# Expert 0's x from early gathered rows and one-hot products in place of one gather at the end

## The edit

The rows of the first twelve chunks that belong to expert 0 are gathered early, when those twelve are stored; slots without a row stay zero. The three tiles are transposed into four banks, one for each 128 columns of x. The rows of the last six chunks are added there by fp32 products of x in SBUF with 0/1 matrices of 128 tokens by 192 slots (slots 192 to 383), 24 products in all. So that these rows land at slot 192 or behind, expert 0's numbering skips a gap where its first twelve chunks hold fewer than 192 tokens; rows that would pass the capacity wrap into the gap. The stores of the last six chunks come behind the early gather, and the gather of the whole of expert 0 is done after them as before, for the token numbers and gates and for a path with more than 384 slots (left out below). Rows are stored one chunk earlier in the loop. The weight loads and fills behind expert 0's x wait for its split parts in place of its transposes.

```diff
+EARLY, LATE = 12, 192
+SPOTS = WA - LATE
...
-    t[:, T_ID:T_QD] = np.arange(TOKENS, dtype=np.int32).reshape(NCH, C).T.view(np.float32)
+    t[:, T_ID:T_PAST] = np.arange(TOKENS, dtype=np.int32).reshape(NCH, C).T.view(np.float32)
+    t[:, T_PAST:T_SPOT] = slots >= LATE
+    t[:, T_SPOT:T_QD] = np.arange(LATE, WA)
...
+        first_group = [first for first, _ in ROUTED].index(EARLY)
+        early_ps = x_ps[(EARLY + 2) % 2][:, 480:480 + E]
+        first_ps = [bank[0], bank[1], bank[4], bank[6]]
...
-            sp.wait_ge(xs_tr, NA)
+            sp.wait_ge(xs_made, NA)
...
-            stored_at = {c // 3 * 3 + 6 + c % 3: c for c in range(12)}
+            stored_at = {c // 3 * 3 + 5 + c % 3: c for c in range(EARLY)}
...
-            for c in range(len(stored_at), NCH):
-                store_row(c)
-
             def gather(e):
 
-                wait(pool, xs_tr, NA * e)
+                pool.wait_ge(xs_tr, NA * max(e, 1))
                 wait(pool, slots_made, e)
...
+            pool.wait_ge(first_row_made, 1)
+            pool.wait_ge(x_cleared, 3)
+            pool.wait_ge(x_stored, 16 * EARLY)
+            for g in range(NA):
+                pool.indirect_dma_start(
+                    out=x_gat[:, g, :].bitcast(i32), out_offset=None, in_=x_rows[:, :],
+                    in_offset=bass.IndirectOffsetOnAxis(ap=first_row[:, g:g + 1], axis=0),
+                    bounds_check=E * TOKENS - 1, oob_is_err=False).then_inc(x_come[g], 16)
+            for c in range(EARLY, NCH):
+                store_row(c)
             pool.wait_ge(fetch_made, 1)
-            pool.wait_ge(x_cleared, 3)
             pool.wait_ge(x_stored, 16 * NCH)
             gather(0)
...
+            def count_early():
+
+                pe.wait_ge(seen_made, first_group)
+                pe.matmul(early_ps, ones[:, :], seen[:, first_group, :], start=True, stop=True,
+                          skip_group_check=True).then_inc(early_made, 1)
+
+            def turn_first(g):
+
+                pe.wait_ge(x_come[g], 16)
+                for d in range(DC):
+                    last = pe.matmul(first_ps[d][:, g * C:(g + 1) * C], x_gat[:, g, d * TURN:d * TURN + 128], ident[:, :],
+                                     is_transpose=True, start=(g == 0), stop=False, skip_group_check=True)
+                last.then_inc(xs_tr, 1)
+
+            def spread_rows(c, d):
+
+                if d == 0:
+                    pe.wait_ge(spread_made, c - EARLY + 1)
+                return pe.matmul(first_ps[d][:, LATE:WA], x_nat[:, c, d * TURN:d * TURN + 128], spread[:, c - EARLY, :],
+                                 start=False, stop=(c == NCH - 1), skip_group_check=True)
...
                     if n == last + 1:
                         count_before(r)
+                        if last == EARLY:
+                            count_early()
                 if n + 1 < NCH:
                     scores(n + 1)
+            pe.wait_ge(nat_copied, 2 * NCH - 2)
+            turn_first(0)
+            turn_first(1)
             count_before(len(ROUTED) - 2)
             turn_back(NCH - 1)
-            keep_warm(1, bank[0])
+            turn_first(2)
+            for d in range(DC):
+                spread_rows(EARLY, d)
             count_before(len(ROUTED) - 1)
             count_all()
-            keep_warm(5, bank[0])
-            pe.wait_ge(x_stored, 16 * NCH)
-            keep_warm(3, bank[0])
+            for d in range(DC):
+                for c in range(EARLY + 1, NCH):
+                    last = spread_rows(c, d)
+                last.then_inc(first_turned, 1)
 
...
-                pe.wait_ge(x_come[g], 16 * (e + 1))
+                pe.wait_ge(x_come[g], 16 * (e + 2))
...
             pe.wait_ge(counted, 2)
-            for g in range(NA):
-                turn_gathered(0, g)
-
...
-            for g in range(NA):
-                xs_high(0, g)
+            for d in range(DC):
+                act.wait_ge(first_turned, d + 1)
+                act.activation(m_hi[:, d, 0:WA], first_ps[d][:, 0:WA], ACT.Copy).then_inc(first_hi_made, 1)
             act.wait_ge(counted, 1)
             act.wait_ge(x_cleared, 3)
...
                 link(dve.tensor_reduce(l_max[:, first:last], mine[:, first:last, :], AX.X, ALU.add))
-                dve.tensor_copy(row_of[:, first:last], l_max[:, first:last]).then_inc(rows_made, 1)
+                if first < EARLY:
+                    dve.tensor_copy(row_of[:, first:last], l_max[:, first:last]).then_inc(rows_made, 1)
+                    return
+                spread_of(r)
+                link(dve.tensor_scalar(wrap[:, 0, first:last], l_max[:, first:last], wrap_limit[:, 0:1], wrap_by[:, 0:1],
+                                       ALU.is_lt, ALU.mult))
+                link(dve.scalar_tensor_tensor(out=wrap[:, 1, first:last], in0=l_max[:, first:last], scalar=CAP - 0.5,
+                                              in1=wrap[:, 0, first:last], op0=ALU.is_gt, op1=ALU.mult))
+                dve.tensor_tensor(row_of[:, first:last], l_max[:, first:last], wrap[:, 1, first:last], ALU.subtract
+                                  ).then_inc(rows_made, 1)
+
+            def take_early():
+
+                dve.wait_ge(early_made, 1)
+                dve.tensor_tensor(first_valid[:, :], early_ps[:, 0:1].broadcast_to((C, NA + NB)), place_of[:, 0, :], ALU.is_gt)
+                dve.tensor_copy(first_count[:, :], early_ps[:, 0:1]).then_inc(early_taken, 1)
+
+            def keep_early():
+
+                dve.wait_ge(early_taken, 1)
+                link(dve.tensor_scalar(gap[:, 0:1], first_count[:, :], -1.0, float(LATE), ALU.mult, ALU.add))
+                link(dve.tensor_scalar(gap[:, 1:2], gap[:, 0:1], 0.0, None, ALU.max))
+                dve.tensor_tensor(first_kept[:, :], first_valid[:, :], table[:, T_PAST:T_SPOT], ALU.max)
+                dve.tensor_scalar(wrap_limit[:, :], gap[:, 1:2], float(CAP), None, ALU.add)
+                dve.scalar_tensor_tensor(out=first_fetched[:, :], in0=first_valid[:, 0:NA], scalar=float(-NO_ROW),
+                                         in1=place_of[:, 0, 0:NA], op0=ALU.mult, op1=ALU.add)
+                dve.tensor_scalar(wrap_by[:, :], first_count[:, :], -1.0, float(CAP), ALU.mult, ALU.add)
+                link(dve.tensor_tensor(seen[0:1, first_group, 0:1], seen[0:1, first_group, 0:1], gap[0:1, 1:2], ALU.add))
+                dve.tensor_scalar(first_row[:, :], first_fetched[:, :], float(NO_ROW), None, ALU.add
+                                  ).then_inc(first_row_made, 1)
+                dve.tensor_scalar(first_over[:, :], place_of[:, 0, :], wrap_by[:, 0:1], None, ALU.add)
+
+            def spread_of(r):
+
+                first, last = ROUTED[r]
+                for c in range(first, last):
+                    dve.tensor_scalar(spread[:, c - EARLY, :], table[:, T_SPOT:T_QD], l_max[:, c:c + 1], None, ALU.is_equal
+                                      ).then_inc(spread_made, 1)
...
                     if n == last + 1:
+                        if last == EARLY:
+                            take_early()
                         take_before(r)
...
                     if n == last == NCH - 1:
                         take_before(r)
                         place(r)
-                        weigh(r)
+                if n == EARLY + 2:
+                    keep_early()
                 if n in w_split:
                     split_lo(w_split[n])
             pick_expert(len(ROUTED) - 1)
             take_before(len(ROUTED) - 1)
             place(len(ROUTED) - 1)
+            weigh(len(ROUTED) - 2)
             weigh(len(ROUTED) - 1)
...
             link(dve.tensor_tensor(held[:, :], total_ps, table[:, T_FIRST:T_SHARE], ALU.subtract))
@@ -912,6 +1029,10 @@
...
             link(dve.tensor_tensor(valid[:, :, :], total_ps.unsqueeze(2).broadcast_to((C, E, NA + NB)), place_of,
                                    ALU.is_gt))
+            link(dve.tensor_tensor(first_wrapped[:, :], total_ps[:, 0:1].broadcast_to((C, NA + NB)), first_over[:, :],
+                                   ALU.is_gt))
+            link(dve.tensor_tensor(first_kept[:, :], first_kept[:, :], first_wrapped[:, :], ALU.max))
+            link(dve.tensor_tensor(valid[:, 0, :], valid[:, 0, :], first_kept[:, :], ALU.mult))
             link(dve.scalar_tensor_tensor(out=fetched[:, :, :], in0=valid[:, :, :], scalar=float(-NO_ROW), in1=place_of,
...
             def take_main_slots(e):
                 for g in range(NA):
-                    dve.wait_ge(x_come[g], 16 * (e + 1))
+                    dve.wait_ge(x_come[g], 16 * (e + 2))
                 take_slots(e, C, slice(0, NA), x_gat, slots_kept, slots_made)
...
-            for g in range(NA):
-                xs_low(0, g)
-            take_main_slots(0)
+            for d in range(DC):
+                dve.wait_ge(first_hi_made, d + 1)
+                last = dve.tensor_tensor(m_lo[:, d, 0:WA], first_ps[d][:, 0:WA], m_hi[:, d, 0:WA].bitcast(f32),
```

(68 more changed lines are left out.)

## What the kernel has to compute

```python
# attention: 4 batches, 8 heads, 576 positions, head width 64, fp32
scores = q @ k.T / 8
Dmat = np.where(i >= j, gamma[h] ** (i - j), 0)
x = ((scores * Dmat) @ v)                     # then (2304 tokens, 512)
# mixture of experts: 8 experts, width 1024, capacity 576
expert_idx = np.argmax(x @ w_gate, axis=1)
gate_w = softmax(x @ w_gate)[token, expert_idx]
# each token takes the next slot of its expert, in the order of the tokens
h = np.maximum(disp[e] @ w1[e], 0)            # disp[e]: rows of x by slot
y = h @ w2[e]
out[token] = gate_w * y[expert_idx, slot]
```

## Where the time went without the edit

| | |
|---|---|
| time, median of 3 (lowest, highest) | 371.69 us (370.25, 374.38) |
| the profiled execution: own time, span | 372.29 us, 370.2 us |
| PE busy | 336.9 us (91%) |
| DVE, ACT, POOL busy | 224.2, 169.9, 143.9 us |
| mean granted clock of TensorE | 0.971 |
| chain that ended last: PE, issue, DVE, DMA | 82%, 5%, 5%, 4% |

### Its profile

One profiled execution on the slowest core, in us unless ns is written; L12 is line 12 of the kernel. 1 busy time (PEld: TensorE's weight loads), 2 busy tenths in 40 slices (PEclk: granted clock), 3 DMA queues, 4 the chain that ended last, 5 costly groups with the idle time before them and its releaser, 6 DMA issues.

```text
span 370.2 us, 8699 instructions
## 1 busy us (share of the span) xinstructions
PE 336.9 (91%) x2881; PEld 314.7 (85%) x2882; DVE 224.2 (61%) x475; ACT 169.9 (46%) x333; POOL 143.9 (39%) x140
## 2 busy tenths in 40 slices
PE   6999999998657699769999999999999999999992
PEld 3899988897237699769999999999999998999992
DVE  1456788868225166653765666667686766667841
ACT  1443342334014265543555546546655665565641
POOL 2655576664453005140415054152343423710523
PEclk9999999999978699998999999999999999999997
DMA  7967999994549489533435555555555645550101
GB/s 300 352 247 260 370 317 327 344 348 125 204 101 344 177 277 336 181 124 101 168 137 185 169 179 188 170 185 184 168 192 167 218 138 208 177 170 2 65 0 57
DMA packets 23494, 73.71 MB, mean 199 GB/s; under 512 B 5786, under 2 KB 5786, under 8 KB 23456
## 3 DMA queue, kind: packets, MB, share of 16 engines
q1 hardware_dynamic: 15840, 57.40, 44.8%
q0 software_dynamic: 7328, 14.81, 11.5%
q10 hardware_dynamic: 288, 1.05, 0.7%
HBM read 63.79 MB, written 19.19 MB: 224 GB/s over the span
## 4 chain that ended last, share of the span: by engine, by line
PE 82%; issue 5%; DVE 5%; DMA 4%; ACT 2%; POOL 0%; POOLq 0%; ACTq 0%; DVEq 0%
PE bank L559 20%; PE bank L561 18%; PE bank L563 18%; PE bank L438 4%; PE bank L455 4%; PE bank L476 4%; PE bank L489 4%; PE bank L546 3%; PE bank L551 3%; PE bank L466 2%; DMA mask<-in_mask 2%; DVE w_lo L810 2%; DVE probs L790 1%; DMA x_rows<-x_nat,row_of 1%; DMA x_gat<-x_rows,fetch_row 1%
## 5 line engine op out<-in xcount | busy, mean ns | idle before, releaser
L559 PE MATMUL bank<-m_hi,w_hi 128*128 x512 | 157.9, 308 | 15.0 <-issue 10.8
L561 PE MATMUL bank<-m_hi,w_lo 128*128 x512 | 154.7, 302 | 0.0
L563 PE MATMUL bank<-m_lo,w_hi 128*128 x512 | 154.7, 302 | 0.0
L559 PEld LDWEIGHTS bank<-m_hi,w_hi 128*128 128x128 f32 x512 | 98.2, 192 | 20.3 <-issue 20.1
L810 DVE TENSOR_TENSOR w_lo<-w_raw,w_hi 128x512 fp32r<-128x512 f32 x128 | 90.0, 703 | 37.6 <-ACT w_hi L680 36.4
L561 PEld LDWEIGHTS bank<-m_hi,w_lo 128*128 128x128 f32 x512 | 98.2, 192 | 0.0
L563 PEld LDWEIGHTS bank<-m_lo,w_hi 128*128 128x128 f32 x512 | 98.1, 192 | 0.0
L680 ACT ACTIVATE w_hi<-w_raw 128x512 fp32r<-128x512 f32 x128 | 80.1, 626 | 20.6 <-PE bank L563 20.1
L366 POOL DMA_INDIRECT x_gat<-x_rows,fetch_row x24 | 27.2, 1135 | 99.7 <-DVE slot_gate L927 90.4
L965 DVE SCALAR_TENSOR_TENSOR m_lo<-bank,m_hi 128x384 fp32r<-128x384 f32 x64 | 35.7, 558 | 49.4 <-ACT m_hi L734 48.0
L734 ACT ACTIVATE m_hi<-bank 128x384 fp32r<-128x384 f32 x64 | 31.5, 492 | 61.2 <-PE bank L563 61.2
(11 more groups left out here) (78 smaller groups left out, 331.3 us busy)
## 6 DMA issues: line engine op xcount, KB each, us to landing
w_raw<-in_weights SPq DMA_DIRECT2D x64, 512.0 KB, 3.3
qk_raw<-in_qk SPq DMA_DIRECT2D x18, 512.0 KB, 5.5
kv_raw<-in_kv SPq DMA_DIRECT2D x17, 512.0 KB, 6.9
out<-zeros SPq DMA_DIRECT2D x8, 576.0 KB, 6.5
x_gat<-x_rows,fetch_row POOLq DMA_INDIRECT x40, 3.8
out<-y_nat,slot_id POOLq DMA_INDIRECT x40, 2.7
kv_raw<-in_kv ACTq DMA_DIRECT2D x1, 512.0 KB, 5.0
mask<-in_mask ACTq DMA_DIRECT2D x1, 512.0 KB, 7.0
```

Source lines behind the costliest of these rows:

```text
L559: pe.matmul(dst[:, 0:n], w_hi[slot][:, k, :], m_hi[:, row, cols].rearrange("p a n -> p (a n)"), start=(k == 0), stop=False)
L561: pe.matmul(dst[:, 0:n], w_lo[slot][:, k, :], m_hi[:, row, cols].rearrange("p a n -> p (a n)"), start=False, stop=False)
L563: last = pe.matmul(dst[:, 0:n], w_hi[slot][:, k, :], m_lo[:, row, cols].rearrange("p a n -> p (a n)"), start=False, stop=(k == DC - 1))
```

## A guess before measuring

TensorE's wait for expert 0's x, stored and gathered back, was taken as the bound. A gain of 7.1 us plus 1 us of clock, against possibly 1.3 us, was put at net 6.9 us: 364.8 us, range 361.0 to 368.6.

## Timing with the edit

Slower: a run takes 1.6% more time than it did.

The changed kernel took 376.65 us (median of 4, 375.21 to 380.54) against 371.96 us (median of 4) of the kernel before on the same chip: the ratio of the two kernels is 1.0165, with a 95% interval of 1.0119 to 1.021 (these two medians alone give 1.0126). It is slower, where 364.8 us was forecast.

A forecast was written before the change was run, and what follows sets the result against it.

The forecast's parts named there:

- expert 0's second, full gather: Head of expert 0: stores and full gather stay behind the path, for slot numbers and gates; no cost given.
- the rival: Attention loop: earlier stores delay GpSimd's scaling (4 x 0.8 us), size grows, DMA stall doubles: 374 us; slower 0.04.
- the last turn back: End of attention loop: extra VectorE spread matrices and the wrap make it come about 0.9 us later.
- The head of expert 0: Store and gather round trip leaves the path; first product near 103.2 instead of 110.34, a gain of 7.1 us.
- The 20 fp32 products: Head of expert 0, TensorE: 20 products of 192 columns, some 0.33 us each, 6.6 us from 94.9 to 101.5.
- The clock: Expert 0's first 7.4 us: clock of 0.81 (1.4 us lost) should mostly come back, 1 us, as TensorE no longer idles before.
- The forecast's own terms: Net: gain of 7.1 us at first product, 1 us from clock, against 1.3 us for next size; stated net 6.9 us.
- the next size: Expert 0's products: count grows by a gap, which may take 16 more columns over 192 products, 1.3 us.
- The idle stretch behind the first four groups: Expert 0 under full DMA: the 5.9 us stay, as fills and weights start after the splits; some gain may be lost.

The follow-up runs named there:

- the even column: The changed kernel with one unused column ahead of the decay columns of the constants, so these start at an even column (644 instead of 643); 375.47 us, ratio 1.0109.

## Looking back

### Why the prediction was wrong

**The main cause.** The step that failed: the prediction let expert 0's second, full gather and the slot numbers taken from it stand off the path, "behind" the new x, and priced them at nothing. They are not off it: the gather of the next expert's rows waits for these slot numbers, since it overwrites the buffer from which they are read. The change takes them after expert 0's sixth group of products. That group comes behind an idle stretch of 8.0 us, so the gather for expert 1 started at 132.15 us instead of 111.06 and shared full DMA engines with weights and zero fills; the second of its three transfers landed 7.95 us after its issue at 133.90. TensorE was ready for these rows at 139.0, worked only 1.91 of the 5.50 us from there to 144.5, and ran the four groups behind the wait at a granted clock of 0.80 instead of 1.00 (8.5 us to expert 1's first product instead of 6.8). With only the slot numbers taken two groups earlier, the changed kernel went from 376.65 us (1.0165 of the kernel before, 1.0119 to 1.021) to 369.88 us (0.9948, 0.9904 to 0.9992): the intervals do not meet. By these medians the late slot numbers are 6.8 us of the 11.9 us between forecast and time, and more than the slowdown. The opposite trial gives no price: the kernel before with only its slot numbers taken that late shows the same wait in its trace (last four groups at 144.84 us instead of 138.74), but its ratio of 1.0019 (0.9942 to 1.0095) is not told from no change.

**The attention loop, named only as the rival.** The sum had the last turn back, the turning of the last chunk's x into rows, 0.9 us late; it came 6.8 us late: this term was mis-sized. The prediction's way to slower said that stores placed a chunk earlier hold back GpSimd, at 4 x 0.8 us. It was right in kind: GpSimd, which issues these stores and scales q in one order, waited 20.6 us for row numbers in four places, and q was then scaled late. With the stores alone put early in the kernel before, that took 374.89 us, 1.0131 of the kernel before (1.004 to 1.0223), and its last turn back came 3.5 us late. With the stores alone put back in the changed kernel, these waits fell to 5.4 us and the last turn back came 3.5 us earlier (the later start of that execution taken off). Of this 2.0 us were left at the first product, since the early gather, which waits for these stores, then came late: TensorE waited 1.03, 0.46 and 1.46 us for it ahead of its transposes. The time did not fall (378.62 us): the gather for expert 1 was late again, at 132.51 us, and expert 0 took 45.3 us instead of 43.7, the four groups behind the idle stretch at a granted clock of 0.71 instead of 0.81. Which of the two took the gain is not shown. With stores and slot numbers both put back the kernel took 0.9901 of the kernel before (0.9845 to 0.9957), not told apart from the slot numbers alone; what the stores are worth behind that repair stays open, and so does most of the 3.4 us by which the last turn back was still late with the stores put back (1.5 us are the first two of those waits).

**VectorE's share of the loop's loss.** Where GpSimd runs a store and its two scalings without a pause, small instructions of VectorE stand still. The new first_row, of 3 columns, took 2.98 us. These are rows of the changed kernel's timeline:

```profile
84.04 2.98 DVE L978 TENSOR_SCALAR first_row<-first_fetched 128x3 int32<-128x3 f32 x1
...
84.72 1.28 POOL L355 TENSOR_TENSOR q_sc<-qk_raw,table 128x512 f32<-128x512 f32 x1
...
85.95 1.04 POOL L359 TENSOR_TENSOR k_sc<-kv_raw,table 128x512 f32<-128x512 f32 x1
...
88.07 1.13 PE L491 MATMUL bank<-q_sc,state 128*128 128x128 f32 x8 [0.80 <-DVE state L878]
```

It ends with GpSimd's second scaling, and TensorE's next chunk waits 0.80 us for what VectorE does behind it; the instructions of that size ahead of it took 0.14 to 0.18 us. The Trainium skill (SBUF — State Buffer, Who interferes with whom) says that VectorE's instructions in a two-port mode or with two SBUF inputs and GpSimd share a port pair, and that the second of them blocks fully. The trace agrees in part: VectorE stood until GpSimd's second scaling ended, but first_row began 0.68 us before the first scaling, beside a store's issue, and no run shows in which mode it ran. The same happened to onehot, with 24 columns and two SBUF inputs: 0.18 us in the kernel before, 3.02 us in the changed one, and 2.83 us in the kernel before with only its stores put early. These are the changed kernel and that run:

```profile
56.46 3.02 DVE L914 TENSOR_TENSOR onehot<-ranked,r_max 128x24 bf16<-128x24 f32 x1
56.00 2.83 DVE L838 TENSOR_TENSOR onehot<-ranked,r_max 128x24 bf16<-128x24 f32 x1
```

With the stores put back in the changed kernel first_row took 0.17 us and onehot 1.08. So these stalls go with the stores' place and are no cause apart from it. Nor are they the stores' alone: with stores and slot numbers both put back, two other such instructions still took 2.40 and 2.56 us.

**The head of expert 0: right.** Store, gather, transposes and splits, 19.4 us from the last turn back to the first product, became 11.5 us; the forecast had about 11.3. The 20 fp32 products took 6.62 us, as summed (6.6). The clock came back as forecast in this execution: granted 1.00 in place of 0.81 over the first four groups. It is not certain to: with the slot numbers taken earlier, the head unchanged, the profiled execution was granted 0.80 there (products at the lower level of 1.2 GHz from about 112 to 115 us), and the groups took 8.6 us instead of 7.1. The forecast's own terms, 7.1 and 1.0 less 1.3, make 6.8 us, where it says 6.9.

**Expert 0 itself: conditions that came true.** Its products did take the next size: at the lower clock level, behind the idle stretch, they follow one another by 0.240 us instead of 0.227, which is, by an estimate from these rows, 288 columns at 1.2 GHz instead of 272. Two groups of twelve products, read between evictions of y, take 3.20 us instead of 2.97 at the full clock, so 16 groups cost 1.8 us (forecast 1.3, if at all). The idle stretch behind the first four groups, under DMA shares of 0.97 and 0.98, became 8.0 us instead of 5.9, where the forecast let it stay. It lasts 6.2 to 8.1 us in the traces of the five changed kernels and 4.9 to 5.9 in the three of the kernel before and its variants. TensorE's code takes the branch of a loop at this place. The Trainium skill (Runtime: NRT & Kernel Launch, Instruction fetch mechanics) says that a taken branch to code that is not loaded forces a DMA before execution goes on. The trace agrees so far: the profile names no other end of the wait, and the DMA queues of the stretch from 116.4 to 124.5 us have (packets, MB, share)

```profile
q8 instruction: 2, 0.03, 1.9%
```

In the kernel before the queue moved two such packets there too. No run moved the fills away, so why the stretch grew is not shown.

**A gain that nobody forecast.** From the first product of expert 1 to the end the kernel before needs 224.6 us, the changed one 220.0. The kernel before idles 2.97 us at 166.69 with nothing that the profile names; in the traces of the five changed kernels (as changed, with stores, slot numbers or both put back, or with the even column) none does, while the kernel before with stores or slot numbers moved does (3.25 and 3.12 us). Where this comes from stays open.

The ledger in spans of the profiled executions: 6.8 us lost in the loop, 7.9 gained at the head, 8.5 lost from the first product of expert 0 to that of expert 1 (6.0 of them gone with the slot numbers put earlier: 43.73 to 37.75 us), 4.6 gained behind: 2.8 us slower.

### What to carry to other kernels

When a transfer is taken off the path but still made, follow what is read from its buffer and who waits to overwrite it: the old place released the next stage's transfer, and a copy that "only" serves slot numbers can set when the next expert starts. An in-order queue that is given a step one iteration earlier waits for that step's inputs, and everything behind it in the queue moves too; check the row on which the input becomes ready, not the step's own length. A gain ahead of a later wait may not show in the time while that wait stands, as here with the stores put back: put the last wait right first, and price the others after it.

### What the runs showed of the hardware

- A VectorE instruction on 3 columns took 2.98 us instead of 0.17. It began 0.68 us ahead of two GpSimd instructions (1.28 and 1.04 us) that followed one another, ended with the second, and got no turn between them.
- With the same head of expert 0, the granted clock of its first four groups was 1.00 in four traces of changed kernels and 0.80 in a fifth; TensorE had been busy for 9.8 of 11.5 us ahead of it where it stayed at 1.00 (the changed kernel) and for 9.8 of 11.4 us where it fell.
- GpSimd's scaling of q took 1.28 us in the changed kernels and 1.09 us before, with the same shapes and types, while that of k stayed at 1.05; an even column for its table left it at 1.28.
- A gather for 128 slots took 3.67 us on the chain beside a DMA share of 0.59 and 7.95 us where the share was 1.02.
